# Preparing the first feed-forward layer's weights during batch 0's keys and values instead of during the query steps

### What is the reference?

```python
def sm(a, b):                                   # softmax over the last axis
    s = scale * (a @ b.transpose(0, 2, 1))
    s = s - s.max(-1, keepdims=True)
    e = np.exp(s)
    return e / (e.sum(-1, keepdims=True) + 1e-09)
agent_v = sm(agents, k) @ v                     # keys and values
x = sm(q, agents) @ agent_v                     # queries
# first feed-forward stage (moe); the second (moe2) has another gate
expert_idx = np.argmax(logits, axis=1)          # logits from normalised x and expert_emb
for e in range(8):
    mask = expert_idx == e
    h = np.maximum(x[mask] @ w1[e], 0.0)        # w1[e]: 128 x 1024
    out[mask] = gate_w[mask, None] * (h @ w2[e])  # w2[e]: 1024 x 128
```

### What does the change do?

The 8 first-layer matrices of the first feed-forward stage are prepared in a count a of 46 steps: a = 0 to 30 are the key steps of batch 0 (half unit a), a = 31 to 45 its value units. Matrix n begins at a = 0, 6, 9, 15, 20, 26, 31 and 37. The parts of a matrix come at a (largest magnitude), a + 2 (TensorE turns the column, VectorE reduces it), a + 3 (TensorE spreads, VectorE scales), a + 4 (high part) and a + 5 (low part). The products of the maxima go to a free bank with semaphores of their own. SyncE issues the loads of keys, values and these weights in one merged order, and the two writes of padding rows move behind the loads of the query steps. The second-layer matrices stay where they were.

```diff
 def weight_step(n):
-    return 2 + 7 * n // 2 if n < E else 33 + 7 * (n - E) // 2
+    return 33 + 7 * (n - E) // 2
+
+def first_step(n):
+    return (11 * n + 1) // 2 if n < 2 else (11 * n - 3) // 2
...
-W_AT = {weight_step(n): n for n in range(2 * E)}
+W_AT = {weight_step(n): n for n in range(E, 2 * E)}
+W_FIRST = {first_step(n): n for n in range(E)}
...
+            turns = []
             for n in range(NU):
-                k_load(n)
-            sp.wait_ge(s_const, 1)
-            pad_group(sp, 0, DUMP, s_dump)
-            pad_group(sp, 1, DUMP, s_dump)
-            for n in range(NU):
-                v_load(n)
-            sp.wait_ge(s_dump, 32)
+                turns.append((2 * n, 2 * (n - 4) + 1 if n >= 4 else -1, k_load, n))
+                turns.append((KH + 1 + n, KH + 2 + n - 4 if n >= 4 else -1, v_load, n))
+            for n in range(E):
+                turns.append((first_step(n), first_step(n - 2) + 6 if n >= 2 else -1, weight_load, n))
+            for need, free, what, n in sorted(turns, key=lambda t: (max(t[1], t[0] - 8), t[0])):
+                what(n)
...
-            for n in range(2 * E):
-                turns.append((weight_step(n), weight_step(n - 2) + 5 if n >= 2 else -1, weight_load, n))
+            for n in range(E, 2 * E):
+                turns.append((weight_step(n), weight_step(n - 2) + 5 if n >= E + 2 else -1, weight_load, n))
             for need, free, what, n in sorted(turns, key=lambda t: (max(t[1], t[0] - 8), t[0])):
                 what(n)
+            sp.wait_ge(s_const, 1)
+            pad_group(sp, 0, DUMP, s_dump)
+            pad_group(sp, 1, DUMP, s_dump)
+            sp.wait_ge(s_dump, 32)
...
+            def first_high(a):                       # ScalarE
+                n = W_FIRST.get(a - 4, -1)
+                if n >= 0:
+                    w_high(0, 0, n)
+
             for k in range(KH + 1):
                 if k < KH:
                     k_copy(k)
                 if k >= 1:
                     s_copy(k - 1)
+                first_high(k)
             for v in range(NU):
                 v_exp(v)
+                first_high(KH + 1 + v)
...
+            def first_weights(a):                    # VectorE
+                n = W_FIRST.get(a, -1)
+                if n >= 0:
+                    w_absmax(0, 0, n)
+                n = W_FIRST.get(a - 2, -1)
+                if n >= 0:
+                    dve.wait_ge(s_wtop, n + 1)
+                    RED(wtop[0:1, 0:1], ps[0:1, 4, 300:300 + P], AX.X, ALU.max).then_inc(s_wrow, 1)
+                n = W_FIRST.get(a - 3, -1)
+                if n >= 0:
+                    dve.wait_ge(s_wall, n + 1)
+                    ch(TS(wsc[:, 6:7], ps[:, 4, 430:431], 1e-30, None, ALU.max))
+                    ch.wait()
+                    w_scale(n)
+                n = W_FIRST.get(a - 5, -1)
+                if n >= 0:
+                    w_low(0, 0, n)
+
-            for n in range(NU):
-                k_max(n)
+            for k in range(KH + 1):
+                if k % 2 == 0 and k:
+                    k_max(k // 2 - 1)
+                first_weights(k)
             top_spread(0)
             top_rows(0)
             for v in range(NU):
                 v_sub(v)
+                first_weights(KH + 1 + v)
...
+            def first_top(a):                        # TensorE
+                n = W_FIRST.get(a - 2, -1)
+                if n >= 0:
+                    pe.wait_ge(FF[0].wam[0], n + 1)
+                    if n:
+                        pe.wait_ge(FF[0].wsc[0], n)
+                    tr(ps[0:1, 4, 300:300 + P], wsc[:, 0:1], ident[:, :]).then_inc(s_wtop, 1)
+                n = W_FIRST.get(a - 3, -1)
+                if n >= 0:
+                    pe.wait_ge(s_wrow, n + 1)
+                    mm(ps[:, 4, 430:431], onef[0:1, :], wtop[0:1, 0:1], start=True, stop=True).then_inc(s_wall, 1)
+
             for k in range(KH + 1):
                 if k < KH:
                     k_turn(k)
                 if k >= 1:
                     k_scores(k - 1)
+                first_top(k)
             top_turn(0)
             top_back(0)
             for v in range(NU):
                 v_sums(v)
+                first_top(KH + 1 + v)
```

More of the change, by code:

```diff
@@ L260, in agent_attention_and_two_routed_ffns @@
         s_dump = sem("s_dump")
+        s_wtop = sem("s_wtop"); s_wrow = sem("s_wrow"); s_wall = sem("s_wall")
         block = ctx.enter_context(nc.Block())
@@ L1024, in av_experts, with w_scale @@
                 dve.tensor_copy(av[0:A, b, D:D + E], ps[0:A, (4, 7)[b], 64:64 + E]).then_inc(s_avx, 1)
-            for n in range(NU):
-                k_max(n)
+            def w_scale(n):
+                w, e = n // E, n % E
+                ch(dve.tensor_copy(wmax[:, 0, e * 2 + w:e * 2 + w + 1], wsc[:, 6 + w:7 + w]))
+                ch(dve.reciprocal(wsc[:, 8 + w:9 + w], wsc[:, 6 + w:7 + w]))
+                ch.wait()
+                TS(wsc[:, 4 + w:5 + w], wsc[:, 8 + w:9 + w], WS, None, ALU.mult).then_inc(FF[0].wsc[w], 1)
+            def first_weights(a):
[10 more added lines that the diff above has]
+                    ch(TS(wsc[:, 6:7], ps[:, 4, 430:431], 1e-30, None, ALU.max))
+                    ch.wait()
+                    w_scale(n)
[6 more added lines that the diff above has]
+                first_weights(k)
             top_spread(0)
@@ L1049, in scores_step @@
                 TT(diff[:, h % 2, :].rearrange("p (c a) -> p c a", a=A), own, bc_e(top, A), ALU.subtract).then_inc(q_diff, 1)
[L1051 to L1057, removed]
             def logit_copy(h):
```

### What did one profiled run look like?

The page is one execution under the profiler, slowest core; times in us unless marked ns, Lnnn a source line. Parts: engine busy times, 40 slices in busy tenths (PEclk is TensorE's granted clock), DMA queues, the critical chain, the costliest instruction groups (busy, mean ns, idle before and its releaser), DMA issues.

```text
span 1521.6 us, 46904 instructions
## 1 busy us (share of the span) xinstructions
PE 1378.8 (91%) x14144; PEld 1063.9 (70%) x14145; DVE 1071.4 (70%) x4236; ACT 885.3 (58%) x2452; POOL 573.4 (38%) x619
## 2 busy tenths in 40 slices
PE   6998898786399999999999999599999999999995
PEld 5888787676176767767677777367777777677774
DVE  2359998897488888888888888555555555555553
ACT  4466465454177767777776777355555555555553
POOL 1005666675533333334333333333333333333333
PEclk8999898896599999999999999789999999999997
DMA  4755563431412221212221111211111111111110
GB/s 133 203 195 179 166 199 100 134 95 53 136 47 60 70 70 56 70 58 75 59 56 42 48 50 43 92 38 51 45 52 45 48 45 45 49 47 50 45 49 28
DMA packets 78721, 118.88 MB, mean 78 GB/s; under 512 B 13183, under 2 KB 44649, under 8 KB 78649
## 3 DMA queue, kind: packets, MB, share of 16 engines
q1 hardware_dynamic: 57401, 71.88, 16.3%
q0 software_dynamic: 20096, 43.99, 9.0%
q10 hardware_dynamic: 1152, 2.13, 0.4%
HBM read 77.59 MB, written 41.54 MB: 78 GB/s over the span
## 4 chain that ended last, share of the span: by engine, by line
PE 51%; DVE 28%; issue 11%; ACT 3%; DVEq 2%; DMA 2%; POOL 1%; SPq 0%; ACTq 0%; POOLq 0%
PE ps L1666 7%; PE ps L1667 7%; PE ps L1668 7%; PE ps L1651 7%; PE ps L1653 7%; PE ps L1652 7%; DVE arena L1331 4%; PE ps L1644 2%; PE ps L1441 2%; PE ps L1466 2%; DVE arena L1254 1%; DVEq L1258 1%; DVE W L873 1%; DVE W L1073 1%; ACT W L601 1%
## 5 line engine op out<-in xcount | busy, mean ns | idle before, releaser
L1331 DVE SCALAR_TENSOR_TENSOR arena<-ps,arena 128x512 f16<-128x512 f32 x736 | 494.8, 687 | 202.4 <-ACT arena L761 186.4
L761 ACT ACTIVATE arena<-ps 128x512 f16<-128x512 f32 x736 | 431.2, 599 | 347.4 <-PE ps L1653 340.7
L1666 PE MATMUL ps<-W,arena 128*128 x2944 | 536.0, 221 | 12.8 <-DVE arena L1331 6.6
L1667 PE MATMUL ps<-W,arena 128*128 x2944 | 535.0, 221 | 0.0
L1668 PE MATMUL ps<-W,arena 128*128 x2944 | 534.8, 221 | 0.0
L1666 PEld LDWEIGHTS ps<-W,arena 128*128 128x128 f16 x2944 | 288.0, 98 | 88.1 <-issue 29.0
L1667 PEld LDWEIGHTS ps<-W,arena 128*128 128x128 f16 x2944 | 288.0, 98 | 60.7
L541 POOL DMA_INDIRECT out<-arena,posi x188 | 182.8, 972 | 351.0 <-DVE posi L1312 298.3
L541 POOL DMA_INDIRECT sorted<-arena,posi x188 | 183.8, 978 | 343.3 <-DVE posi L966 293.7
L1668 PEld LDWEIGHTS ps<-W,arena 128*128 128x128 f16 x2944 | 288.2, 98 | 0.0
L1651 PE MATMUL ps<-arena,W 128*128 128x512 f16 x736 | 281.3, 382 | 6.8 <-issue 3.2
(11 more groups left out here) (240 smaller groups left out, 2034.4 us busy)
## 6 DMA issues: line engine op xcount, KB each, us to landing
arena<-sorted SPq DMA_DIRECT2D x96, 260.0 KB, 2.6
W<-in_k SPq DMA_DIRECT2D x28, 384.0 KB, 3.7
W<-in_v SPq DMA_DIRECT2D x28, 384.0 KB, 5.3
W<-in_q SPq DMA_DIRECT2D x28, 384.0 KB
wst<-in_moe_w SPq DMA_DIRECT2D x16, 512.0 KB, 4.2
wst<-in_moe_w POOLq DMA_DIRECT2D x16, 512.0 KB, 4.6
sorted<-arena,posi POOLq DMA_INDIRECT x188
out<-arena,posi POOLq DMA_INDIRECT x188, 2.2
```

The source lines that it names most:

```text
L761: act.activation(hh[c], ps[:, c % 4, :], ACT.Relu).then_inc(f.hhi, 1)
L1331: STT(hl[c], ps[:, c % 4, :], 0.0, hh[c], ALU.max, ALU.subtract).then_inc(f.hlo, 1)
L1666: mm(out, hh[c][:, at], wh, start=first, stop=False, skip_group_check=True)
L1667: mm(out, hh[c][:, at], wl, start=False, stop=False, skip_group_check=True)
```

### What were the times without the change?

| | |
|---|---|
| time, median of 3 runs | 1526.05 us (1523.12 to 1526.06) |
| the profiled execution's own time | 1523.24 us |
| its span | 1521.6 us |
| PE, DVE, ACT, POOL busy in the span | 91%, 70%, 58%, 38% |
| mean granted TensorE clock | 0.947 of full speed |

### What did the forecast say?

VectorE was taken to bound the query steps, TensorE after the change and in batch 0's keys. Minus 15 us there plus 11 us in keys and values gave about 4 us faster, 1522 us, range 1511 to 1537 us.

### Faster or slower?

New time over old: 1.0043, so close to no change.

The changed kernel takes 1530.4 us (median of 9 runs, 1529.45 to 1535.37) against 1525.65 us before (9 runs, 1519.48 to 1527.49). The ratio of the two is 1.0043, with a 95% interval of 1.0027 to 1.0059: it is slower by 0.4%, where about 4 us faster was forecast.

The account below looks back on a forecast made before the run.

Parts of the forecast that it names:

- The gain was 15 us: Query steps, 100 to 240 us: VectorE loses 28 us of work, TensorE becomes tighter at about 93% busy, 15 us gained.
- The loss was 11 us: Keys and values of batch 0: TensorE held up 1.65 us for each of six matrices, about 1 us under the values.
- The load of 4 MB more: Keys and values of batch 0: the added weight loads should fit, with the DMA share at 0.67.
- The way to the other side: Keys: slow staging slots make third-and-later matrices late, TensorE stands 1.5 to 2 us more each; 1533 us; slower had chance 0.34.
- All three engines are nearly full: Keys of batch 0, six matrices added: VectorE's 13 us become about 33, ScalarE's 23 about 30, TensorE already busy 32.1 of 33.

### Why was the prediction wrong?

The forecast was 4 us faster, from a gain of 15 us in the query steps and a loss of 11 us in the keys and values. The kernel became slower, by a ratio of 1.0043 (1.0027 to 1.0059). The measured 1530.4 us lies inside the range that was given (1511 to 1537 us); the direction was wrong. **The main cause is that new waits stop TensorE while keys and values are processed: the first query transpose comes 26.2 us later (103.6 us instead of 77.4), more than the 17.9 us that the query steps became shorter.** Of these 26.2 us, 2.4 lie ahead of the first key transpose; in the two stages TensorE idles for 18.2 us instead of 3.9 and is busy for 9.4 us more, part of this at the lower clock behind the longest wait. With one of VectorE's waits moved, TensorE's small products placed ahead of the value sums and two loads issued later, the same work took 1520.01 us.

- *The gain was 15 us: right in kind, a little small.* VectorE was called the tighter engine of the query steps, and TensorE the one that would bound them next, at about 93% busy. The query steps fell from 285.2 to 267.3 us, by 17.9 us, and from 100 to 240 us TensorE is now busy for 129 of 140 us, 92%, and VectorE for 109. The sizes in between were off: over the query steps VectorE's busy time fell by 20.4 us, where 28 were counted, and TensorE's by 13.7, where about 5 were.
- *The loss was 11 us: this is the step that failed.* It was worked out as 1.65 us for each of six matrices in the keys (0.85 for ScalarE's high part between two copies, 0.8 for TensorE's two products and its wait for the maximum) and about 1 us for two under the values. VectorE's own waits, and the work that stands behind them in its program, had no term. The measured 26.2 us split up so:
  - *2.4 us at the start, which the forecast didn't have.* The load of 4 MB more was said to fit. It does fit later, but GpSimd's first index operation begins at 15.1 us instead of 12.7, behind a first burst of loads that now holds two weight matrices, and all keys wait for its constants. With these two loads issued later it began at 13.1 to 13.7 us; that alone gained no time, because the first matrix still waited for GpSimd's maximum of the next point.
  - *6.7 us for the first matrix instead of 1.65.* VectorE took that matrix's maximum only at 26.2 us, because in its program it stands behind a wait for GpSimd's maximum of the second gate's weights. In the kernel before the same wait held up nothing but VectorE's key maxima, which nobody needs soon. Now TensorE stood 3.35 us for it, and the granted clock fell to 0.50 (1.2 GHz) until about 33 us. With that wait moved behind the values, and nothing else, the first six key steps grew by 1.0 us instead of 6.7 and the kernel took 1526.74 us, 3.7 us less.
  - *9.9 us for the next five, 2.0 each against 1.65 forecast.* The sum was nearly right, its terms less so. TensorE's waits for ScalarE's copies behind high parts come to 2.4 us (0.5 to 0.7 each, four of them), less than 0.85 for every matrix. Its waits for the maximum (0.4 to 0.6 us each) and for the reduced column (0.9 us once), its own two products and the breaks at them take the other 7.5 us, 1.5 for each matrix instead of 0.8.
  - *7.1 us under the values instead of 1.* VectorE has time to spare there, so the cost was put near nothing. But VectorE now waits for a product that TensorE does behind the sums of the step, and the subtraction of the next unit stands behind that wait. Subtraction, exponential and sums then run one after another, and TensorE idles 7.4 us for exponentials, where it was 1.3 us before. With the products ahead of the sums, and nothing else, the stage fell from 31.6 to 25.8 us and the kernel took 1526.28 us, 4.1 us less.
- *The way to the other side was named wrongly.* It was to be the two staging slots, with loads that come late, for a loss of 22 us and a time of 1533 us. These numbers came near the measured ones by luck: in the changed kernel VectorE waits for a weight load once, for 0.4 us. The wait does exist: with the edits of the next point and every later part of a matrix moved one step on, VectorE waited 2.48 us for the third matrix, whose load had to wait for its slot, and TensorE stood 2.64 us behind that.
- *All three engines are nearly full: wrong as a reason.* VectorE's and ScalarE's work was counted rightly (33 and 30 us), but in the keys of the changed kernel TensorE is busy for 40.1 of 52.1 us, VectorE for 32.2 and ScalarE for 30.4. With the wait for GpSimd's maximum behind the values, the products ahead of the sums and the first two weight loads behind GpSimd's constants, the same work took 10.4 us less than in the changed kernel, 1520.01 us or 0.9976 (0.9962 to 0.9991) of the kernel before.

What stays with those three edits is 12.1 us in the keys, 2.0 per matrix. Part of that is order too: over two matrices that the late load of the third did not touch, the cost fell from 2.6 to 1.7 us each when their parts came a step later. How much of the 12.1 us could go altogether stays open, because the late load took the gain away again: the kernel with the parts a step later took 1522.33 us. No run tests the merged order of the loads and the later writes of the padding rows by themselves.

The Trainium skill (PSUM — Partial Sum Buffer, Engine vs sequencer instructions) says that the queues of ScalarE, VectorE and GpSimdE are strict FIFO. The trace agrees: under the values VectorE stood 4.81 us at a reduction while the next unit's subtraction waited behind it.

### What carries over to other kernels?

Idle time of an engine is room for more work only if the new work doesn't make it wait for an engine that waits for it in turn: before work is moved into a stage, write down for each new wait what stands behind it in that engine's program, and how far ahead of the bottleneck that engine ran until then. A wait that cost nothing where it stood, as the one for the gate's maximum, becomes expensive when something urgent is put behind it. Place a producer's small instruction ahead of the long work of its step, so that the answer is made beside that work.

### What did the runs show of the hardware?

One stop of TensorE cost more than its length. A wait of 3.35 us was followed by the granted clock at 0.50, the lower of its two levels, from 28 to 32 us, and the first six key steps took 13.9 us; with that wait gone they took 8.2, 5.7 us less. In the kernel with the parts of a matrix a step later, a wait of 2.64 us and one of 0.87 us shortly behind it were also followed by 0.50, from 40 to 44 us. In the changed kernel waits of 0.4 to 0.9 us in the keys, and of 1.2 to 1.6 us under the values, left it at 1.00. The Trainium skill (TensorE: Matmul & The Clock Gate, Part 1) names the same two levels, and says that idleness brings the lower one.

GpSimd pauses twice at the start with nothing in the profile to wait for, and each pause is longer where the loads of two weight matrices run beside it. Over the seven kernels profiled, the first lasts 8.3 to 9.3 us without these loads in the first burst and 10.7 to 11.5 us with them; the second, ahead of the maximum of the gate's weights, lasts 6.0 to 6.4 us with only key loads beside it, and 7.7 to 7.9 us with the two weight loads issued as it begins. Why, no run shows. The Trainium skill (GPSIMD Engine Reference, Instruction dispatch) tells of about 6 us that the first call of a freshly loaded kernel takes, with no instruction in the profile. The second pause of 6.07 us in the kernel before is close to that; that it is such a load, the profile doesn't show.
